# One softmax for both pairs of a group, and one tap per group moved from GpSimd to TensorE

### Which function is being tuned?

```
w = softmax of weight_gen over its 7 taps                  # (4, 4224, 8 heads, 7)
x1[b,s,h,:] = sum_k w[b,s,h,k] * x_pad[b, s+k, h, :]       # causal, 6 zero rows ahead; x is (4, 4224, 192)
u  = x1 + real(fft over tokens and channels of x1)
x2 = u + relu(normalised(u) @ w_ch1) @ w_ch2
theta = x2 @ w_theta;  zr, zi = x2*cos(theta), x2*sin(theta)
y  = w_tok_r @ zr + w_tok_i @ zi                           # over the 4224 tokens
u3 = x2 + y;  out = u3 + relu(u3 @ w_ch)
```

### Which lines change?

Both pairs of a group share one softmax: one tile `win` for both, one load step, and steps that run once per group on twice the data. Their places between the products change: maximum and shift of the next group stand in the first pair, sum, guard, inverse and norm in the second. ScalarE's exponential runs once per group, behind the copy of the first pair's x1. Every pair has four head taps and two tail taps; before, pair 0 had five and one, and pair 1 four and two. Group 0 and the last pair keep their three head taps.

```diff
-        win = [alloc(A, f"win{h}", [P, 48, K]) for h in range(2)]
+        win = alloc(A, "win", [P, 2, 48, K])
...
-        HEAD_TAPS = ((1, 2, 3, 4, 5), (1, 2, 3, 4))
-        TAIL_TAPS = ((6,), (5, 6))
-        TAP_ORDER = ((1, 2, 6, 3, 4, 5), (1, 5, 2, 6, 3, 4))
+        HEAD_TAPS = (1, 2, 3, 4)
+        TAIL_TAPS = (5, 6)
+        TAP_ORDER = (1, 5, 2, 6, 3, 4)
...
-            return 3 * h if opening(g) else 9 * g + 5 * h - 3
+            return 3 * h if opening(g) else 8 * g + 4 * h - 2
...
# SyncE
-            def load_w(g, h):
+            def load_w(g):
                 if g:
 
-                    sp.wait_ge(tap_ready, heads(g - 1, h) + 1)
-                for b in range(2):
-                    sp.dma_start(win[h][:, 24 * b:24 * b + 24, :].rearrange("p (j h) k -> p j (h k)", j=3),
-                                 wgen_v[:, 2 * h + b, ds(3 * g, 3), :]).then_inc(g_in[h], 16)
+                    sp.wait_ge(tap_ready, heads(g - 1, 0) + 1)
+                for h in range(2):
+                    for b in range(2):
+                        sp.dma_start(win[:, h, 24 * b:24 * b + 24, :].rearrange("p (j h) k -> p j (h k)", j=3),
+                                     wgen_v[:, 2 * h + b, ds(3 * g, 3), :]).then_inc(g_in, 16)
...
             for g in range(1, NG):
-                load_w(g, 0)
+                load_w(g)
                 if g > 1:
                     store_x1(g - 2, 1)
                 load_x(g, 0)
-                load_w(g, 1)
                 store_x1(g - 1, 0)
                 load_x(g, 1)
...
# VectorE
-            def top_weight(g, h):
-
-                dve.wait_ge(g_in[h], 32 * (g + 1))
-                dve.tensor_reduce(soft_max(h), win[h][:], AX_X, ALU.max)
+            def top_weight(g):
+
+                dve.wait_ge(g_in, 64 * (g + 1))
+                dve.tensor_reduce(soft_max, win[:], AX_X, ALU.max)
...
             def first_tap(g, h):
-
-                norm(g, h)
-                dve.drain()
                 dve.wait_ge(x_in[h], 16 * (g + 1))
                 weigh(g, h, 0)
 
-            def convolve(g, h, following):
-
-                def soft(step):
-                    if following:
-                        step(*following)
-
-                order = TAP_ORDER[h]
-                weigh(g, h, order[0])
-                soft(top_weight)
-                weigh(g, h, order[1])
+            def convolve_first(g, more=True):
+
+                order = TAP_ORDER
+                weigh(g, 0, order[0])
+                weigh(g, 0, order[1])
+                if more:
+                    top_weight(g + 1)
+                weigh(g, 0, order[2])
                 dve.drain()
-                soft(shift)
-                weigh(g, h, order[2])
-                weigh(g, h, order[3])
-                soft(total)
-                weigh(g, h, order[4])
+                if more:
+                    shift(g + 1)
+                for k in order[3:]:
+                    weigh(g, 0, k)
+                first_tap(g, 1)
+
+            def convolve_second(g):
+
+                order = TAP_ORDER
+                weigh(g, 1, order[0])
+                total(g + 1)
+                weigh(g, 1, order[1])
                 dve.drain()
-                soft(guard)
-                weigh(g, h, order[5])
+                guard(g + 1)
+                weigh(g, 1, order[2])
                 dve.drain()
-                soft(inverse)
+                inverse(g + 1)
+                for k in order[3:]:
+                    weigh(g, 1, k)
                 dve.drain()
-                soft(first_tap)
...
+                norm(g + 1)
                 dve.drain()
-            convolve(0, 0, (0, 1))
-            convolve(0, 1, (1, 0))
-            convolve(1, 0, (1, 1))
-            convolve(1, 1, (2, 0))
+                first_tap(g + 1, 0)
...
# ScalarE
-            def exps(g, h):
-                act.wait_ge(w_shift, 2 * g + h + 1)
-                act.activation(win[h][:], win[h][:], ACT.Exp).then_inc(w_exp, 1)
+            def exps(g):
+                act.wait_ge(w_shift, g + 1)
+                act.activation(win[:], win[:], ACT.Exp).then_inc(w_exp, 1)
...
             def step_a(g, first=False, more=True):
                 for h in range(2):
-                    if more:
-                        exps(g + 1, h)
                     evac_x(g, h)
+                    if more and not h:
+                        exps(g + 1)
                     if h:
                         evac_t(g, 0)
                     elif not first:
```

More of the change, by code:

```diff
@@ L181, in token_fourier_mixer @@
         x_in = [sem(f"x_in{h}") for h in range(2)]
-        g_in = [sem(f"g_in{h}") for h in range(2)]
+        g_in = sem("g_in")
         w_shift, w_exp = sem("w_shift"), sem("w_exp")
@@ L438, in z_at @@
             return t[par][:, o, ds(jj, 1), :].rearrange("p o x -> p (o x)")
-        HEAD_TAPS = ((1, 2, 3, 4, 5), (1, 2, 3, 4))
-        TAIL_TAPS = ((6,), (5, 6))
-        TAP_ORDER = ((1, 2, 6, 3, 4, 5), (1, 5, 2, 6, 3, 4))
+        HEAD_TAPS = (1, 2, 3, 4)
+        TAIL_TAPS = (5, 6)
+        TAP_ORDER = (1, 5, 2, 6, 3, 4)
         def final(g, h):
             return isinstance(g, int) and (g, h) == (NG - 1, 1)
-        FIRST_TAILS = ((6, 4, 5), (5, 6, 4))
+        FIRST_TAILS = (5, 6, 4)
         def opening(g):
@@ L454, in head_taps @@
         def head_taps(g, h):
-            return (1, 2, 3) if final(g, h) or opening(g) else HEAD_TAPS[h]
+            return (1, 2, 3) if final(g, h) or opening(g) else HEAD_TAPS
         def tail_taps(g, h):
-            return FIRST_TAILS[h] if opening(g) else TAIL_TAPS[h]
+            return FIRST_TAILS if opening(g) else TAIL_TAPS
         def heads(g, h):
-            return 3 * h if opening(g) else 9 * g + 5 * h - 3
+            return 3 * h if opening(g) else 8 * g + 4 * h - 2
         def tails(g, h):
-            return 3 * h if opening(g) else 3 * g + h + 3
+            return 3 * h if opening(g) else 4 * g + 2 * h + 2
         def four(t):
@@ L476, in soft_w @@
             return banks[:, 6 + h, 0:48 * K].rearrange("p (q k) -> p q k", k=K)
[L478 to L482, removed]
+        soft_all = banks[:, 6:8, 0:48 * K].rearrange("p h (q k) -> p h q k", k=K)
+        soft_max = banks[:, 6:8, 48 * K:48 * K + 48]
+        soft_sum = banks[:, 6:8, 48 * K + 48:48 * K + 96]
         def tap_w(h, k):
@@ L520, in load_x @@
                 elif g:
-                    sp.wait_ge(tap_ready, heads(g - 1, h) + len(HEAD_TAPS[h]))
+                    sp.wait_ge(tap_ready, heads(g - 1, h) + len(HEAD_TAPS))
                 sp.dma_start(xin[h][:].rearrange("p b r d -> p b (r d)"),
@@ L528, in store_x1 @@
                 sp.dma_start(x1_tok[:, ds(3 * g, 3), BH * h:BH * h + BH], x1s[h][:]).then_inc(x1_out[h], 16)
+            load_w(0)
             for h in range(2):
-                load_w(0, h)
                 load_x(0, h)
@@ L810, in _, with shift, total, guard @@
             dve.memset(half_pi[:], float(np.pi / 2)).then_inc(s_halfpi, 1)
-            def top_weight(g, h):
-                dve.wait_ge(g_in[h], 32 * (g + 1))
-                dve.tensor_reduce(soft_max(h), win[h][:], AX_X, ALU.max)
-            def shift(g, h):
-                dve.tensor_tensor(win[h][:], win[h][:], soft_max(h).unsqueeze(2).broadcast_to([P, 48, K]),
-                                  ALU.subtract).then_inc(w_shift, 1)
[L822 to L836, removed]
+            def top_weight(g):
+                dve.wait_ge(g_in, 64 * (g + 1))
+                dve.tensor_reduce(soft_max, win[:], AX_X, ALU.max)
+            def shift(g):
+                dve.tensor_tensor(win[:], win[:], soft_max.unsqueeze(3).broadcast_to([P, 2, 48, K]),
+                                  ALU.subtract).then_inc(w_shift, 1)
+            def total(g):
+                dve.wait_ge(w_exp, g + 1)
+                dve.reduce_sum(soft_sum, win[:], AX_X)
+            def guard(g):
+                dve.tensor_scalar(soft_sum, soft_sum, 1e-9, None, ALU.add)
+            def inverse(g):
+                dve.reciprocal(soft_sum, soft_sum)
+            def norm(g):
+                dve.tensor_tensor(soft_all, win[:], soft_sum.unsqueeze(3).broadcast_to([P, 2, 48, K]), ALU.mult)
             def weigh(g, h, k):
@@ L882, in convolve @@
                 dve.drain()
-                soft(first_tap)
-            for step in (top_weight, shift, total, guard, inverse, first_tap):
-                step(0, 0)
+                norm(g + 1)
                 dve.drain()
-            convolve(0, 0, (0, 1))
-            convolve(0, 1, (1, 0))
-            convolve(1, 0, (1, 1))
-            convolve(1, 1, (2, 0))
+                first_tap(g + 1, 0)
+            for step in (top_weight, shift, total, guard, inverse, norm):
+                step(0)
+                dve.drain()
@@ L892, in _ @@
+            first_tap(0, 0)
+            for g in range(2):
+                convolve_first(g)
+                convolve_second(g)
             with dve.Fori(2, NG - 1) as g:
```

(9 more changed lines are left out.)

### What did one profiled run look like?

How to read it: one execution, slowest core, us unless ns; L and a number is a source line. 1 busy time by engine, 2 the same in 40 slices (tenths; PEclk the granted TensorE clock), 3 DMA queues, 4 the chain that set the end, 5 groups by cost and what they waited for, 6 DMA issues and landing times.

```text
span 3081.0 us, 56282 instructions
## 1 busy us (share of the span) xinstructions
PE 3016.2 (98%) x17402; PEld 2851.7 (93%) x17402; DVE 2485.8 (81%) x4461; ACT 1350.3 (44%) x2669; POOL 1625.9 (53%) x1534
## 2 busy tenths in 40 slices
PE   6898999999999999999999999999999999999999
PEld 4666589988988999999999999999999999999999
DVE  8998778888878887878788787878878787887777
ACT  2233466676675333433343343333334343334444
POOL 7997146776775554545354454545545454553221
PEclk9999999999999999999999999999999999999999
DMA  7886923333333666656666666666656665565442
GB/s 273 284 292 203 323 95 127 103 128 114 114 129 134 230 241 225 228 203 237 222 225 230 216 228 216 235 219 222 234 215 225 219 240 216 216 234 174 138 153 68
DMA packets 213165, 618.40 MB, mean 201 GB/s; under 512 B 19963, under 2 KB 61227, under 8 KB 210923
## 3 DMA queue, kind: packets, MB, share of 16 engines
q1 hardware_dynamic: 202714, 593.84, 54.8%
q10 hardware_dynamic: 10298, 22.72, 2.1%
HBM read 399.75 MB, written 216.66 MB: 200 GB/s over the span
## 4 chain that ended last, share of the span: by engine, by line
PE 72%; DVE 12%; POOLq 6%; issue 3%; ACT 3%; DVEq 2%; POOL 1%; ACTq 1%; DMA 0%; SPq 0%
PE banks L1903 64%; POOLq L1251 6%; PE banks L1714 3%; DVE hl L945 3%; DVE angle L967 2%; ACT un L1528 2%; PE banks L1817 1%; DVE angle L964 1%; PE banks L1819 1%; POOL head L1249 1%; DVEq L966 1%; DVE stats L991 1%; DVE ur L950 1%; ACT zsc L1503 1%; DVE yr L950 1%
## 5 line engine op out<-in xcount | busy, mean ns | idle before, releaser
L1903 PE MATMUL banks<-zh,wh 128*128 128x384 f32 x3828 | 1286.7, 336 | 8.6 <-DVE rbuf L1047 4.7
L1903 PE MATMUL banks<-zh,wl 128*128 128x384 f32 x3828 | 1280.2, 334 | 0.0
L1903 PE MATMUL banks<-zl,wh 128*128 128x384 f32 x3828 | 1279.5, 334 | 0.0
L1047 DVE TENSOR_TENSOR rbuf<-rbuf,banks 128x384 f32<-128x384 f32 x1161 | 642.4, 553 | 298.5 <-PE banks L1903 262.1
L1903 PEld LDWEIGHTS banks<-zh,wh 128*128 128x128 f32 x3828 | 719.5, 188 | 10.6 <-DVE wl L979 5.6
L1903 PEld LDWEIGHTS banks<-zl,wh 128*128 128x128 f32 x3828 | 719.5, 188 | 0.0
L1903 PEld LDWEIGHTS banks<-zh,wl 128*128 128x128 f32 x3828 | 719.0, 188 | 0.0
L1288 POOL TENSOR_TENSOR wsum<-wraw 128x384 f32<-128x384 f32 x176 | 178.8, 1016 | 1014.3 <-DVE wl L979 888.3
L1514 ACT ACTIVATE wh<-wsum 128x384 fp32r<-128x384 f32 x704 | 370.9, 527 | 693.1 <-PE banks L1903 687.1
L1514 ACT ACTIVATE wh<-wraw 128x384 fp32r<-128x384 f32 x528 | 278.5, 528 | 500.0 <-PE banks L1903 500.0
L979 DVE TENSOR_TENSOR wl<-wsum,wh 128x384 fp32r<-128x384 f32 x664 | 450.6, 679 | 29.9 <-ACT wh L1514 2.8
(11 more groups left out here) (160 smaller groups left out, 4474.0 us busy)
## 6 DMA issues: line engine op xcount, KB each, us to landing
wraw<-w_pairs SPq DMA_DIRECT2D x176, 768.0 KB, 6.7
rbuf<-y_scr SPq DMA_DIRECT2D x175, 768.0 KB, 5.7
y_scr<-rbuf SPq DMA_DIRECT2D x159, 768.0 KB, 4.0
xin<-x_pad SPq DMA_DIRECT2D x22, 1728.0 KB, 7.8
z_scr<-zsc SPq DMA_DIRECT2D x33, 768.0 KB, 4.0
zraw<-z_scr SPq DMA_DIRECT2D x33, 768.0 KB, 7.4
x_scr<-x1s SPq DMA_DIRECT2D x22, 576.0 KB, 3.1
mbuf<-m_scr SPq DMA_DIRECT2D x33, 384.0 KB, 3.3
```

The lines of the kernel that those rows point to most:

```text
L1047: dve.tensor_tensor(part, part, dst(k, i), ALU.add).then_inc(r_done, 1)
L1903: last = pe.matmul(dst, l[w][:, q, :], r[par][:, operand, q, :], start=starts and q == 0 and t == 0, stop=q == 2 and t == 2, skip_group_ch ...
```

### How fast was the old version?

| | us |
|---|---|
| time, median of 3 runs | 3081.81 (3081.28 to 3086.97) |
| the profiled execution's span | 3081.0 |
| TensorE busy | 3016.2 (98%) |
| VectorE busy | 2485.8 (81%) |
| GpSimd busy | 1625.9 (53%) |
| ScalarE busy | 1350.3 (44%) |
| chain of waits: TensorE | 72% of the span |
| chain of waits: GpSimd additions, line 1251 | 6% |

### Did it help?

Change in run time: +3.0%.

| | before | after |
|---|---|---|
| time, median | 3083.69 us (3081.28 to 3086.97, 4 runs) | 3176.15 us (3172.38 to 3179.81, 4 runs) |
| profiled span | 3081.0 us | 3175.4 us |
| last GpSimd addition of the convolution begins | 280.48 us | 372.67 us |
| first large token product begins | 973.0 us | 1065.2 us |
| one group in the middle | 25.1 us | 34.0 us |

The change makes the kernel slower: ratio 1.0299, 95% interval 1.0286 to 1.0311. Both the end of the convolution and the start of the large products come 92.2 us later, and the span grows by 94.4 us, so nearly all of the loss lies in the convolution; the stages between it and the large products take as long as before (692.5 us), and the large products 2.2 us more.

What follows compares the result with a forecast made beforehand. GpSimd bounds the convolution at 25.1 us per group; after the change VectorE's 22.9 us of work plus stalls of 6.5 and 6 make about 35.5. Ten groups add about 100 us: 3180 us, range 3145 to 3210.

Steps and rivals of the forecast that it cites:

- The bound before: Convolution: GpSimd sets the pace, busy 23.62 of 25.10 us per group, its nine additions of 2.63 us filling the period.
- VectorE's own work: VectorE per group: 24.1 us falls to 22.9, as softmax halves of 0.50 us merge into wholes of about 0.86.
- The wait for the load: VectorE ahead of the maximum: next group's weights land 6.5 us after issue (5.0 to 10.5), a stall of 6 to 7 us.
- The wait for the exponential: VectorE ahead of the sum of exponentials: 10 us chain, 4 us of products meanwhile, a stall of about 6 us.
- The chain: From third head product: two additions (5.5 us), TensorE's sum (2.5), copy (1.13), exponential (about 0.8), 10 us in all.
- The sum: Turn of the group loop: 22.9 + 6.5 + 6, about 35.5 us per group in place of 25.1.
- The other side: Loads and exponentials arrive in time, TensorE bounds the group at 24 us, about 3071 us; chance of faster 0.04, same 0.03.

### Why was the prediction right?

The prediction was 3180 us; measured were 3176.15 us. The main cause of the loss is that VectorE stands still twice in each turn of the loop over groups, about 5.2 us for the load of the tap weights and 5.95 us for the exponential, because the change puts each step of the softmax too near behind what it needs. A turn grew from 25.1 to 34.0 us, and the convolution ended 92.2 us later.

**The bound before.** The prediction had GpSimd's nine additions per group as the limit, with TensorE at 24 us and VectorE at 24.1 us close behind if one was taken away. Right: with only the taps moved the turn was 24.07 us, TensorE busy in 23.94 of them, and the kernel took 3074.14 us (0.9966 of before). With only the softmax merged, and its steps placed so that their waits hold up nobody, GpSimd still bound (busy 112.7 of 120 us, as before) and the kernel took 3086.03 us (1.0008).

**VectorE's own work.** It was put at 22.9 us a turn. The measured turn of 34.07 us less its two waits, 5.30 us at its end and 5.95 us in it, is 22.8 us. The halves of the softmax of 0.50 us became wholes of 0.86 us, as estimated.

**The wait for the load.** Forecast 6 to 7 us, measured 5.2. The place was right, the reason only half: the prediction took the time from issue to landing (6.5 us) as the load's own. The runs show that it is its place in the queue. Releasing the load 2.8 us earlier, behind the x load and the Fourier constants as in the change, gained nothing (3177.11 us): its landing took 2.9 us longer, and the maximum began no earlier. Issued ahead of them it landed in 2.2 us and the wait was gone from the third group on (3137.24 us). The Trainium skill, page "DMA: Bandwidth & Descriptors", section "Queues, rings and completion order", says that each DMA engine takes the descriptors of one ring in their order. By that rule the small load would come after the 2.7 MB ahead of it and gain nothing from an earlier issue behind them; the two runs agree, with 8.2 us behind and 2.2 us ahead.

**The wait for the exponential.** Forecast about 6 us, measured 5.95. The chain was read rightly: third head product, two additions on GpSimd, TensorE's sum (forecast 2.5 us, measured 2.20), the copy, the exponential. Moving only the sum of exponentials behind three more products, 3.9 us of work, cut the wait to 2.17 us and the time to 3139.65 us. What the prediction did not see is a second thing ahead of the exponential. With the exponential put ahead of the copy of x1 again, VectorE still waited about 3 us a turn and the kernel took 3142.35 us, since ScalarE then had to finish the copy of the transform of the pair before, which TensorE makes only after a tail tap that is late itself because of the load. With maximum and shift put later as well, the load held up nothing, and the exponential still stood behind that copy: VectorE waited 3.4 to 5.2 us a turn (3104.77 us). Nor are the two waits independent. With maximum and shift alone put later the wait for the load fell from 56.0 to 7.7 us over the stage, but the wait for the exponential stayed (63.0 for 62.1 us), because without the pause for the load GpSimd and TensorE had not caught up when the third head product was done (3124.97 us).

**The sum.** 35.5 us a turn was forecast; measured turns are 34.0 us, with early ones of 30.5, 35.2 and 35.8. The one error of size in the terms is the load (6.5 for 5.2 us), 13 us in ten turns. Ten turns at 10.4 us more would be 104 us, the forecast took 98 of them, and the median moved by 92.5 us.

**The other side.** If load and exponential had been in time, TensorE would have bound the group at 24 us and the kernel would have taken about 3071 us, the prediction said. Built so, with the exponential ahead of the copy, maximum and shift behind the first pair's products and the sum behind four products of the second pair, it took 3069.91 us, 0.9954 of before (0.9938 to 0.9971), with turns of 23.6 us and TensorE busy in all of 120 us. With the weights' load ahead of the x load as well it took 3068.37 us. So the idea of the change was sound, and its order of steps cost 106 us. How much of that gain the merged softmax adds to the moved tap is not settled: 3069.91 and 3068.37 us stand against 3074.14 us, not measured side by side, and the intervals of the ratios overlap.

**What is left open.** The large token products begin 92.2 us later and the span is 94.4 us longer, so 2.2 us more were lost within them; the four times of the kernel after lie 7.4 us apart, so this may be chance, and no run looked for it. Nor was the lag in the clock, named below, tried by itself.

### What carries over to other kernels?

When steps are merged or moved in a software pipeline, write down for each step what it waits for and how much of its own engine's work lies between, in microseconds. Here the load of the weights had about half a group, 12 us, between its release and the maximum, and was left one product, 1.3 us. The sum of exponentials was put behind a chain of 9.7 us, from the third head product through GpSimd, TensorE and ScalarE, with 3.8 us of products to fill it. Together that cost 11 us a turn, while VectorE and GpSimd had less to do and TensorE only 3 us more (24.9 for 21.7 us), far from filling the turn. A step's place in an in-order list is a dependency as well: the exponential needed only the shift, but stood behind a copy that ended 11.6 us after the shift, and a small load needed 2.2 us, but stood behind 2.7 MB; releasing such a step earlier gained nothing here, only its place or the work put in between did. And the length of such a chain is not fixed: this one took 9.7 us while its engines could catch up during another wait, and about 1.6 us more with that wait taken away.

### What did the hardware show beyond the prediction?

The load of the weights, four transfers of 84 KB, landed 5.3 us after its issue behind the 1728 KB x load and the 1024 KB of constants on the same queue, 8.2 us when issued 2.8 us earlier, still behind them, and 2.2 us when issued ahead of them. The x load, now second, took 8.1 us in place of 6.8 (medians between 120 and 240 us), which delayed nothing here; with the exponential early, maximum, shift and sum late as well, VectorE did wait 3.8 us for x, in 4 times, without cost to TensorE, which was busy throughout.

A wait can lengthen the next one through TensorE's clock. With the load ahead of x, turns with the same work took 30.24 us at a granted clock of 0.94 (a mean of stretches at 2.4 GHz and some at 1.2 GHz) and 28.72 us at 1.00. Ahead of one of the slower ones the sum of `head`, after TensorE had stood idle 2.62 us, took 3.29 us: the granted clock read 1.00 up to 138 us and 0.50 from there to 141. Ahead of the faster one it took 2.20 us after 2.61 us of idleness, at 1.00 throughout. TensorE did not make up the time: its next sum of `head`, for which the exponential waits, began 1.7 us after GpSimd's last addition ended, and in the faster turn 0.05 us after. That is about the 1.5 us by which VectorE's wait was longer. Why the clock fell in one and not in the other after the same pause, no run here tells.
